# Attention, a dense layer and routed experts in one launch: the last token block goes tile by tile through copy, transpose and gate products, and two weight pieces move on GpSimd

### Which function is being tuned?

```python
def _attn_ref(q, k, v, tau):              # 4 batches, 8 heads, 576 rows, head size 64
    scores = scale * np.matmul(q, k.transpose(0, 1, 3, 2))
    thresh = np.max(scores, axis=-1, keepdims=True) - tau
    scores = np.where(scores >= thresh, scores, -1000000000.0)
    scores = scores - np.max(scores, axis=-1, keepdims=True)
    attn = np.exp(scores)
    attn = attn / (np.sum(attn, axis=-1, keepdims=True) + 1e-09)
    return np.matmul(attn, v).astype(np.float32)

def _moe_ref(x, w_in, w_out):             # 2304 tokens, 512 -> 2048 -> 512
    h = x @ w_in
    g = h - np.tanh(h)
    return (g @ w_out).astype(np.float32)

def _moe2_ref(x, w_gate, w_output_gate, w1, w2):   # 8 experts, 512 -> 1024 -> 512
    logits = x @ w_gate
    e_idx = np.argmax(logits, axis=1)
    ...
    gate_w = probs[np.arange(N), e_idx]
    eom = 1.0 / (1.0 + np.exp(-(x @ w_output_gate)))
    for e in range(E):
        mask = e_idx == e
        ...
        h = np.maximum(x[mask] @ w1[e], 0.0)
        ye = h @ w2[e]
        out[mask] = gate_w[mask, None] * eom[mask, e, None] * ye
```

### What does the change do?

In the last block the transposes of a 128-token tile are issued between the down products of the later tiles, and the gate products (`logits`) of tiles 0 and 1 follow between the transposes; TensorE's wait for the last activations moves ahead of the last down products. ScalarE copies each tile's transpose right after the next tile's rows, and its last block leaves the loop. GpSimd subtracts two of the four `w1` pieces before the last scatter, and the other two after the scatter and after the table is ready.

```diff
@@ -532,10 +532,10 @@
                     o = part * EH + n * (EH // 2)
                     pool.dma_start(w_sb[:, columns(2 * s * EW + o, EH // 2)], w_experts[e][:, o:o + EH // 2]).then_inc(whi_loaded[part][n], 16)
 
-            def split_lo(e, s, part):
+            def split_lo(e, s, part, pieces=range(PIECES)):
 
                 raw_part = (w1_raw, w2_raw)[part]
-                for n in range(PIECES):
+                for n in pieces:
                     if n % (PIECES // 2) == 0:
                         pool.wait_ge(whi_loaded[part][n // (PIECES // 2)], 16 * e + 16)
                     pool.wait_ge(wraw_loaded[part][n], 16 * e + 16)
@@ -546,8 +546,10 @@
             pool.wait_ge(h_ready, BLOCKS * FC)
             load_hi(0, 0, 0)
             load_hi(0, 0, 1, (0,))
-            split_lo(0, 0, 0)
+            split_lo(0, 0, 0, (0, 1))
             scatter_rows(BLOCKS - 1)
+            pool.wait_ge(table_ready, 2)
+            split_lo(0, 0, 0, (2, 3))
             pool.wait_ge(xr_loaded[0], 16)
             load_hi(0, 0, 1, (1,))
             split_lo(0, 0, 1)
@@ -744,16 +746,30 @@
                     last = product(f, j)
                 last.then_inc(y_ready, 1)
 
-            def last_downs(k):
+            def last_down(k, j):
+
+                product(FC - 2, j)
+                last = product(FC - 1, j)
+                if j < BT - 1:
+                    last.then_inc(ytile_ready, 1)
+                else:
+                    last.then_inc(y_ready, 2)
+
+            def last_downs(k, closing=False):
 
                 down_waits(k, FC - 2)
                 down_waits(k, FC - 1)
-                for j in range(BT):
-                    product(FC - 2, j)
-                    last = product(FC - 1, j)
-                    if j < BT - 1:
-                        last.then_inc(ytile_ready, 1)
-                last.then_inc(y_ready, 2)
+                last_down(k, 0)
+                last_down(k, 1)
+                if closing:
+                    transpose_y(k, 0, tails[0], True)
+                last_down(k, 2)
+                if closing:
+                    transpose_y(k, 1, tails[1], True)
+                    logits(k, 0)
+                    transpose_y(k, 2, tails[2], True)
+                    logits(k, 1)
+                    logits(k, 2)
 
             def transpose_y(k, j, into=tps, alone=False):
 
@@ -780,7 +796,7 @@
                     last = pe.matmul(rps[:, j * E:j * E + E], ones[:, :], counts[:, j, :], start=False, stop=True)
                 last.then_inc(ranks_done, 1)
 
-            def tokens_block(k, s, start):
+            def tokens_block(k, s, start, closing=False):
                 for f in range(FC):
                     hidden(k, f, s)
                     if f >= 2:
@@ -792,20 +808,16 @@
                             logits(k - 1, f // 2 - 1)
                         if f == 12:
                             ranks(k - 1)
-                last_downs(k)
+                if closing:
+                    pe.wait_ge(g_ready, BLOCKS * FC)
+                last_downs(k, closing)
 
             tokens_block(0, 0, True)
             with pe.Fori(0, (BLOCKS - 1) // 2) as j:
                 tokens_block(2 * j + 1, 1, False)
                 tokens_block(2 * j + 2, 0, False)
-            tokens_block(BLOCKS - 1, 1, False)
-            last_block = BLOCKS - 1
-            pe.wait_ge(g_ready, BLOCKS * FC)
-            for j in range(BT):
-                transpose_y(last_block, j, tails[j], True)
-            for j in range(BT):
-                logits(last_block, j)
-            ranks(last_block)
+            tokens_block(BLOCKS - 1, 1, False, closing=True)
+            ranks(BLOCKS - 1)
 
             pe.wait_ge(lg_read, BLOCKS)
             pe.matmul(lps[:, 0:E], ones[:, :], counts[:, BT, :], start=True, stop=True).then_inc(total_done, 1)
@@ -924,7 +936,7 @@
                 wait(act, g_ready, F - 1)
                 act.activation(tanh_sb[f % 2][:, :], hps[f % 2], ACT.Tanh).then_inc(tanh_ready, 1)
 
-            def copy_rows(k):
+            def copy_rows(k, closing=False):
 
                 wait(act, scattered, 16 * BT * k)
                 for j in range(BT):
@@ -933,6 +945,10 @@
                     else:
                         act.wait_ge(y_ready, FC * (k + 1))
                     act.activation(rows[:, j, 0:D], yps[j], ACT.Copy).then_inc(rows_ready, 1)
+                    if closing and j >= 1:
+                        copy_yt(k, j - 1, tails[j - 1])
+                if closing:
+                    copy_yt(k, BT - 1, tails[BT - 1])
 
             def copy_yt(k, j, source=tps):
                 act.wait_ge(yt_done, BT * k + j + 1)
@@ -949,7 +965,7 @@
                 act.wait_ge(zsum_ready, k + 1)
                 act.activation(zexp[:, :], zsum[:, :], ACT.Exp, scale=-1.0).then_inc(zexp_ready, 1)
 
-            def tokens_block(k, start):
+            def tokens_block(k, start, closing=False):
                 for f in range(FC):
                     tanh(k, f)
                     if not start:
@@ -957,13 +973,12 @@
                             copy_yt(k - 1, f // 2 - 1)
                         if f == 10:
                             gate_exponentials(k - 1)
-                copy_rows(k)
+                copy_rows(k, closing)
 
             tokens_block(0, True)
-            with act.Fori(1, BLOCKS) as k:
+            with act.Fori(1, BLOCKS - 1) as k:
                 tokens_block(k, False)
-            for j in range(BT):
-                copy_yt(BLOCKS - 1, j, tails[j])
+            tokens_block(BLOCKS - 1, False, True)
             gate_exponentials(BLOCKS - 1)
 
 
```

### Where does the old version spend its time?

The page is one execution under the profiler, slowest core; times in us unless marked ns, Lnnn a source line. Parts: engine busy times, 40 slices in busy tenths (PEclk is TensorE's granted clock), DMA queues, the critical chain, the costliest instruction groups (busy, mean ns, idle before and its releaser), DMA issues.

```text
span 1090.5 us, 21877 instructions
## 1 busy us (share of the span) xinstructions
PE 1024.0 (94%) x6809; PEld 879.8 (81%) x6810; DVE 553.1 (51%) x1423; ACT 333.8 (31%) x621; POOL 402.6 (37%) x410
## 2 busy tenths in 40 slices
PE   3999999999999999999999999998399999999894
PEld 3788888888888989989898898997288888888783
DVE  3899999999985543434334434343323222232221
ACT  2666666666661111121111111212022222222120
POOL 5546354454622010120200301004576665757540
PEclk9999999999999999999999999999599999999998
DMA  7675656567425250030300300005698778787510
GB/s 220 188 239 150 204 177 208 163 200 222 147 51 147 68 145 1 21 67 1 87 0 0 87 0 29 1 1 200 204 412 308 250 240 275 247 263 241 192 69 19
DMA packets 60929, 156.53 MB, mean 144 GB/s; under 512 B 10590, under 2 KB 22878, under 8 KB 56800
## 3 DMA queue, kind: packets, MB, share of 16 engines
q1 hardware_dynamic: 34688, 74.51, 22.0%
q0 software_dynamic: 23184, 76.05, 21.6%
q10 hardware_dynamic: 3024, 5.53, 1.6%
HBM read 139.78 MB, written 17.59 MB: 144 GB/s over the span
## 4 chain that ended last, share of the span: by engine, by line
PE 75%; DVE 12%; DMA 5%; issue 3%; POOL 1%; POOLq 1%; ACT 0%; SPq 0%; DVEq 0%
PE psum L718 18%; PE psum L726 17%; PE psum L860 10%; PE psum L840 9%; PE psum L620 7%; PE psum L667 5%; DVE rowmax_sb L1021 4%; DVE prob L1032 4%; PE psum L631 4%; DMA w_sb<-w_experts 2%; PE psum L645 1%; PE psum L771 1%; PE psum L850 1%; DVE thr L1026 1%; DMA out<-y_out,y_tok 1%
## 5 line engine op out<-in xcount | busy, mean ns | idle before, releaser
L543 POOL TENSOR_TENSOR w_sb<-w_raw,w_sb 128x1024 f32 (+1 forms) x64 | 150.8, 2386 | 90.7 <-DMA w_sb<-w_experts 90.7
L1110 DVE TENSOR_TENSOR g<-psum,tanh 128x384 f32<-128x384 f32 x96 | 53.4, 557 | 231.3 <-ACT tanh L925 231.2
L891 ACT ACTIVATE prob<-psum,thr 128x576 f32<-128x576 f32 x144 | 106.8, 742 | 127.2 <-DVE thr L1026 127.2
L925 ACT ACTIVATE tanh<-psum 128x384 f32<-128x384 f32 x96 | 47.2, 492 | 292.4 <-PE psum L718 292.4
L718 PE MATMUL psum<-x_hi,win_hi 128*128 128x384 f32 x384 | 132.5, 345 | 1.3 <-DVE g L1110 1.3
L718 PE MATMUL psum<-x_hi,win_lo 128*128 128x384 f32 x384 | 129.2, 336 | 0.0
L718 PE MATMUL psum<-x_lo,win_hi 128*128 128x384 f32 x384 | 128.9, 336 | 0.0
L620 PE MATMUL psum<-klo,qst 128*128 128x288 f32 x320 | 104.8, 344 | 25.3 <-POOLq L462 15.7
L519 POOL DMA_INDIRECT routed<-rows,slot x18 | 19.2, 1066 | 294.4 <-DVE slot L1180 290.8
L840 PE MATMUL psum<-w_sb,xt_hi 128*128 x368 | 119.3, 405 | 2.8 <-DVE xt_lo L1256 2.3
L860 PE MATMUL psum<-w_sb,ht_hi 128*128 x368 | 116.6, 398 | 4.5 <-DVE ht_lo L1262 4.0
(11 more groups left out here) (149 smaller groups left out, 1806.5 us busy)
## 6 DMA issues: line engine op xcount, KB each, us to landing
w_raw<-w_experts SPq DMA_DIRECT2D x64, 512.0 KB, 4.8
w_sb<-w_experts POOLq DMA_DIRECT2D x32, 1024.0 KB, 9.4
raw<-qk SPq DMA_DIRECT2D x16, 640.0 KB, 5.1
khi<-qk POOLq DMA_DIRECT2D x16, 640.0 KB, 5.3
qst<-qk POOLq DMA_DIRECT2D x16, 576.0 KB, 4.4
xr<-routed ACTq DMA_DIRECT2D x21, 257.0 KB, 5.2
raw<-qk SPq DMA_DIRECT2D x16, 288.0 KB, 4.2
x_t<-xpair SPq DMA_DIRECT2D x16, 288.0 KB, 2.2
```

The source lines that it names most:

```text
L543: pool.tensor_tensor(w_sb[:, columns(o + EW, CH)], raw_part[:, n * CH:n * CH + CH], w_sb[:, columns(o, CH)], ALU.subtract).then_inc(wlo_re ...
L891: act.activation(two(prob[g % 3][:, a * SEQ:a * SEQ + SEQ]), score[a], ACT.Exp, bias=thr[:, a, 1:2], scale=SCALE).then_inc(exp_ready, 1)
L1110: dve.tensor_tensor(g_sb[f % 2][:, :], hps[f % 2], tanh_sb[f % 2][:, :], ALU.subtract).then_inc(g_ready, 1)
```

### How fast was the old version?

| | |
|---|---|
| time, median of 3 runs | 1086.04 us (1084.86 to 1089.9) |
| the profiled execution: time / span of its profile | 1092.08 us / 1090.5 us |
| TensorE matmul busy | 1024.0 us (94% of the span) |
| VectorE busy | 553.1 us (51%) |
| ScalarE busy | 333.8 us (31%) |
| GpSimd busy | 402.6 us (37%) |
| DMA | 156.53 MB, mean 144 GB/s |

### What happened to the run time?

About level: a run takes 0.38% less time than it did.

| | before | after |
|---|---|---|
| median, 20 runs of each | 1090.06 us | 1085.12 us |
| lowest | 1084.86 us | 1081.77 us |
| ratio | | 0.9962, 95% interval 0.9946 to 0.9978 |
| the profiled execution: time / span | 1092.08 / 1090.5 us | 1081.77 / 1080.2 us |

0.9962 of 1090 us is 4.1 us saved, with an interval from 2.4 to 5.9 us; the ratio leaves out one slow run of each kernel (1689.43 and 2071.55 us). The two profiled executions lie at opposite ends of their kernels' scatter and differ by 10.3 us, so the spans can't be compared as they stand; the gain has to be read stretch by stretch.

What follows compares the result with a forecast made beforehand. The prediction took the serial stretch between dense layer and experts as what counts, with TensorE nearly always busy among the experts, so savings there last. Terms -3.0 and -0.1 us: 1086.0 - 3.1 = 1083 us, between 1080.5 and 1086.5.

Steps and rivals of the forecast that it cites:

- The term for VectorE: Last block's gates: L1128 and L1130, 1.10 and 2.26 us, held up by GpSimd, shrink to about 0.2 us each, saving 3.0 us.
- The interleaving, 0 to 0.3 us: Last down products, transposes and gate products: TensorE is the limit, the same 8.44 us of matmuls remain; gain 0 to 0.3 us.
- Everything behind moves up by as much: After the two VectorE operations: slots, scatter, pads and first rows all come 3.0 us sooner.
- The late pieces fit under the scatter: GpSimd's other two pieces, 4.64 us, run during scatter and first row load, and should be ready before the first expert product.
- The way to a slower end: Late pieces hold up first expert product and w2 load by 4.64 us; a longer pause costs TensorE's clock another microsecond: 1089 us.
- GpSimd is done before VectorE begins: Ahead of the last scatter: GpSimd's two pieces end near 760.1 us, before VectorE begins at about 760.9 us.

### Why was the prediction right?

It forecast 1083.0 us from a baseline of 1086.0, that is 3.1 us or 0.29% less. Measured were 0.9962 of before, about 4.1 us (2.4 to 5.9), and in a second comparison, of 10 runs against 13, 0.9976, 2.6 us (1.1 to 4.2). Both intervals hold 3.1 us. The median itself, 1085.12 us, is above 1083.0 because the kernel before also came out higher over 20 runs, 1090.06 instead of 1086.04. That it still lies in the range of 1080.5 to 1086.5 is partly luck: 3.1 us off 1090.06 would have been 1087.0, outside. The saving and its cause are what was foreseen.

**The main cause.** GpSimd's subtractions of the first expert's weights, each about 2.3 us, held two small VectorE operations on the critical path. In the kernel before, four pieces ran from 755.42 to 764.70 us. The operations that pick each token's expert, `ldiff` (1.10 us) and `lrank` (2.26 us), fell into the third and the fourth and ended with them, at 762.45 and 764.74 us. With two pieces moved behind the slot table, both take 0.18 us, and from the read of the gate logits to the slots' cast it is 3.81 us instead of 6.80. That the cause is GpSimd was shown in three ways. GpSimd's part of the change alone gave the same 3.80 us, and a time 0.9967 of before (0.9947 to 0.9987). With three pieces left ahead, `ldiff` kept 1.24 us and ended within 0.03 us of the third piece, while `lrank` took 0.18 us. With all four left ahead and only the interleaving made, both were held (1.36 and 2.26 us), and the time was 0.9996 of before (0.9974 to 1.0018). The experts' weights, which were loading all the while, are not the cause: the changed kernel's two operations took 0.18 us each while the DMA engines were as busy (share 1.02 from 759 to 762 us).

An earlier block of the kernel before, in which GpSimd has nothing to subtract, shows the undisturbed price:

```profile
580.02 0.18 DVE L1128 TENSOR_TENSOR ldiff<-lg,lmax 128x24 f32<-128x24 f32 x1
580.24 0.18 DVE L1130 SCALAR_TENSOR_TENSOR lrank<-ldiff,fall 128x24 f32<-128x24 f32 x1
```

The Trainium skill (SBUF — State Buffer, section Who interferes with whom) says that a VectorE instruction with two SBUF inputs contends with a GpSimd instruction that reads SBUF, and that the second to issue is blocked until the first is done. This case's trace agrees, with 1.10 and 2.26 us against 0.18, and also in who is not held: the copy out of PSUM (0.21 us) and the reduction with one input (0.18 us) ran at their usual price inside the same subtractions. So did, among the experts, the subtraction of 128x512 with one input in PSUM and one in SBUF (`xt_lo`): 11 times it began inside a piece in the profile before, and took 0.68 to 0.69 us, as elsewhere.

**The term for VectorE, 3.36 - 0.4 = 3.0 us.** Right in mechanism and size: 3.00 us came off the two operations and 2.99 us off the stretch around them.

**The interleaving, 0 to 0.3 us.** Right, for the reason given: TensorE has the same products to do, and it was the limit there. From the last wait for VectorE to the read of the logits it was 8.45 and 8.44 us in two profiles of the kernel before, and 8.32 and 8.45 us in two of the changed one: 0 to 0.13 us. What the prediction didn't say is that this gain depends on the other one. With four pieces ahead of the scatter, the end of `lrank` is set by GpSimd, and logits that are ready sooner only lengthen `ldiff` (1.36 us with the interleaving alone, 1.10 and 1.20 us before).

**Everything behind moves up by as much.** Right within the scatter of DMA landings. From the last block's first row copy to the first expert product it was 27.30 and 28.21 us in two profiles of the kernel before, and 24.32 and 24.45 us in two of the changed one. From the same copy to the transposes of the second sorted rows it was 36.54 and 36.26 us, and 33.18 and 33.63 us: 3.4 and 3.0 us between the means. GpSimd's part alone gave 34.14 us there and the interleaving alone 37.46, so one profile is good to about 1 us. From there on TensorE is nearly always busy, and the time shows it.

**The late pieces fit under the scatter.** Right: they end at 772.42 us, the first expert product starts at 776.80 and waited for its rows. The way to a slower end (late pieces that hold up the first product, 1089 us) had 4.4 us to spare and did not occur.

**GpSimd is done before VectorE begins.** Right, but by less than said. The prediction had 0.8 us between the second piece's end and the read of the logits; in the first profile after it was 0.35 us (758.73 against 759.08), since the pieces start when the weight load lands, and in the second 0.82 us (759.33 against 760.15).

**What only looked like gain.** The first two profiles differ by 10.3 us, and 5.3 us of that lie among the experts, where the two kernels run the same program. There TensorE had paused 5.0 us before and 1.7 us after, which is 3.3 us. Profiled once more, the changed kernel paused 4.0 us and the kernel before 1.7. So these pauses come with the run; nothing shows that the change sets them. Another 1.4 us is TensorE's clock: behind the pause that ended at 1026.00 us in the first profile before, the granted clock was 0.50 (1.2 GHz) until 1029 us, and the first nine products there took 3.54 us; behind a pause of 2.38 us in the changed kernel's second profile it stayed at 1.00 (2.4 GHz), and they took 2.15 us. The remaining 0.6 us is open.

That pause came through an output store. In the kernel before:

```profile
1011.98 1.04 POOL L565 DMA_INDIRECT out<-y_out,y_tok  x1 [0.30 <-issue]
...
1023.85 0.75 DVE L1269 TENSOR_SCALAR y_out<-psum,meta 128x512 f32<-128x512 f32 x1 [11.86 <-DMA out<-y_out,y_tok]
...
1024.58 1.28 DVE L1262 TENSOR_TENSOR ht_lo<-psum,ht_hi 128x512 fp32r<-128x512 f32 x2
...
1026.00 1.22 PE L860 MATMUL psum<-w_sb,ht_hi 128*128 x2 [2.36 <-DVE ht_lo L1262]
```

TensorE waited for `ht_lo`, which stood in VectorE's queue behind `y_out`, and that waited for a store which GpSimd had issued at 1011.98 us, after a round of pieces. GpSimd's rounds had fallen behind: the one from 828.49 us starts 5.1 us later than its like in the first profile after (823.40), the one from 1021.02 us 11.3 us later (1009.75). The trace puts GpSimd's long idle times there down to the landing of the experts' weights (6.2 to 8.0 us a round from 940 us on in the first profile before, 6.0 to 7.4 us in the first after, the last round of each left out); what makes a load land late in one run and not in the next was not tested and stays open. The 4.1 us of the 20 runs may hold a share of it: 3.0 to 3.1 us are accounted for, and the remaining 1.0 us is inside the interval.

### What carries over to other kernels?

When a tiny VectorE operation takes microseconds, look at what GpSimd runs at that moment: if the operation's end falls on the end of a GpSimd instruction, it was held, and GpSimd's work can be moved to where VectorE has nothing on the path, even if it comes later. Reordering an engine that is already busy back to back gave almost nothing here (0 to 0.13 us). And before two profiles are subtracted, anchor them on one event and divide them into stretches; half of the difference seen here was the scatter of a stage that the change doesn't touch.

### What did the runs show of the hardware?

A small operation isn't spared. The two held operations have 24 elements a partition and both inputs in SBUF. A copy of 2 elements a partition with a single SBUF input was held too. It is a row of the kernel before, late among the experts, with its timeline neighbour on GpSimd, whose four pieces end about every 2.34 us from 1021.02 on:

```profile
1021.02 9.36 POOL L543 TENSOR_TENSOR w_sb<-w_raw,w_sb 128x1024 f32 x4 [8.00 <-DMA w_sb<-w_experts]
...
1024.52 0.14 DVE L1270 CAST y_tok<-meta 128x1 int32<-128x1 f32 x1
...
1025.77 2.29 DVE L1252 COPY meta<-xr 128x2 f32<-128x2 f32 x1
```

It ends at 1028.06 us, and the third piece, at 1021.02 + 3 x 2.34, at 1028.04; in the same kernel this copy took 0.17 us when GpSimd was idle at its start (778.66 us). The same section of the Trainium skill counts plain copies among the operations that can take the SBUF ports which VectorE shares with GpSimd; this row agrees. All 23 executions of the copy in this profile fall in line: 13 began with no piece running and took 0.16 or 0.17 us; 10 began inside a piece, took 0.31 to 2.44 us, and ended at most 0.06 us behind the end of a piece. The cast of 1 element a partition between two SBUF tiles (`y_tok`) began inside a piece 11 times and was never held (0.14 or 0.15 us); what sets it apart from the copy no run here shows. The copies cost 18.6 us in all instead of about 3.9; whether any of it reaches the time was not tested.

The other unexpected thing is how sharp the hold is: in the cases above the held operation ends within 0.1 us of the piece that held it.
